# A recurrent-memory and gated-layer kernel: operand a transposed behind the state matmuls, r double-buffered, y stored from SyncE

### What does this kernel compute?

```python
for t in range(S):                      # B, H, S, D = 4, 8, 768, 40
    y[:, :, t] = einsum('bhd,bhde->bhe', r_t, state)
    Sa = einsum('bhde,bhe->bhd', state, a_t)
    state = state * w_t[:, :, None, :] - einsum('bhd,bhe->bhde', Sa, b_t)
    state = state + einsum('bhd,bhe->bhde', v_t, k_t)
x = y.transpose(0, 2, 1, 3).reshape(B, S, H * D)
# layer 1: gelu(x @ w_in), split in u and v; v normalized, mixed over tokens by w_sg (768x768);
#          x + (u * v) @ w_out
# layer 2: relu(x @ w_in2), a 3-tap convolution over tokens, sigmoid gate, @ w_out2
```

### Which lines change?

TensorE transposes a of unit `u` behind the state matmuls and the transposes of the state of chunk `c`, where it did so ahead of them; the ring of scaled a has 9 places where it had 10. r has two raw buffers with a semaphore each, and is loaded two units ahead where it was one. The four stores of y of every second step are issued by SyncE, between the loads of v and the stores of M, where ScalarE issued them at the end of its step. SyncE waits for one semaphore more before its last load of x.

```diff
-    RE, RA, RN, RK, RR, RV = 12, 10, 9, 12, 2, 2
+    RE, RA, RN, RK, RR, RV = 12, 9, 9, 12, 2, 2
...
-        t.raw_r = sb("raw_r", [P, H, HP])
+        raw_r0 = sb("raw_r0", [P, H, HP])
+        t.raw_r = [raw_r0, sb("raw_r1", [P, H, HP])]
...
-                if ur is not None and ur + 1 < NU:
+                if ur is not None and ur + 2 < NU:
                     sp.wait_ge(r_full, ur + 1)
-                    load_r(ur + 1)
+                    load_r(ur + 2)
                 cv = chunk(s - 1 - LAG)
                 if cv is not None and cv + RV < NC:
                     sp.wait_ge(vt_full, cv + 1)
                     load_v(cv + RV)
+                cy = chunk(s - 1 - LAG - 1)
+                if cy is not None and cy % 2 == 1:
+                    sp.wait_ge(y_done, cy + 1)
+                    for be, bi in SIDES:
+                        rows = x_t[2 * bi + be].rearrange("(h e) s -> e h s", e=D)[:, :, (cy - 1) * C:(cy + 1) * C]
+                        sp.dma_start(rows, y_t[bi * HP:bi * HP + D, :, be, :]).then_inc(gm.x0_out if cy == NC - 1 and bi + be == 0 else y_out, 16)
...
+                    if u == 6:
+                        load_r(1)
...
             sp.wait_ge(gm.x0_out, 16)
+            sp.wait_ge(gm.x_hi, NK)
             load_x(slice(gm.xa, S))
...
-                cy = chunk(s - LAG - 1)
-                if cy is not None and cy % 2 == 1:
-                    act.wait_ge(y_done, cy + 1)
-                    for be, bi in SIDES:
-                        rows = x_t[2 * bi + be].rearrange("(h e) s -> e h s", e=D)[:, :, (cy - 1) * C:(cy + 1) * C]
-                        act.dma_start(rows, y_t[bi * HP:bi * HP + D, :, be, :]).then_inc(gm.x0_out if cy == NC - 1 and bi + be == 0 else y_out, 16)
...
-                    wait_raw(pe, "a", a_in, u)
-                    transposes(p2[:, 0], four(raw["a"][pair % 2], u % 2)).then_inc(a_full, 1)
+
+                    def turn_a():
+                        wait_raw(pe, "a", a_in, u)
+                        transposes(p2[:, 0], four(raw["a"][u // 2 % 2], u % 2)).then_inc(a_full, 1)
+
+                    if c is None:
+                        turn_a()
...
                     last.then_inc(s_full, 1)
                 if c is not None:
+                    if u is not None:
+                        turn_a()
                     pe.wait_ge(x_out, 2 * c + 2)
...
-                    pe.wait_ge(r_in, 32 * (ur + 1))
+                    pe.wait_ge(r_in[ur % 2], 32 * (ur // 2 + 1))
```

More of the change, by code:

```diff
@@ L192, in attention_part @@
         first_in = {n: sem(f"first_in_{n}") for n in "wkba"}
-        r_in = sem("r_in")
+        r_in = [sem(f"r_in{n}") for n in range(2)]
         v_in = [sem(f"v_in{n}") for n in range(RV)]
@@ L312, in load_r @@
                 for be in range(2):
-                    sp.dma_start(raw_r[be * HP:(be + 1) * HP, :, 0:D], rows_of(r, 2 * (v_ % 2) + be, v_ // 2)).then_inc(r_in, 16)
+                    sp.dma_start(raw_r[v_ % 2][be * HP:(be + 1) * HP, :, 0:D], rows_of(r, 2 * (v_ % 2) + be, v_ // 2)).then_inc(r_in[v_ % 2], 16)
             def load_v(c):
@@ L458, in _ @@
                     pool.memset(buf[:, :, :, D:HP], 0.0).then_inc(padded, 1)
-            pool.memset(raw_r[:, :, D:HP], 0.0).then_inc(padded, 1)
+            for buf in raw_r:
+                pool.memset(buf[:, :, D:HP], 0.0).then_inc(padded, 1)
             pool.memset(ident[:], 0.0).then_inc(const_step, 1)
@@ L755, in _ @@
             pe.wait_ge(mask_step, 5)
-            pe.wait_ge(padded, 9)
+            pe.wait_ge(padded, 10)
             def transposes(bank, tiles):
@@ L888, in _ @@
                         pe.wait_ge(s_out, c + 1)
-                    transposes(p1[:, 1], [raw_r[:, 2 * h:2 * h + 2].rearrange("p x d -> p (x d)") for h in range(4)]).then_inc(r_full, 1)
+                    transposes(p1[:, 1], [raw_r[ur % 2][:, 2 * h:2 * h + 2].rearrange("p x d -> p (x d)") for h in range(4)]).then_inc(r_full, 1)
                 if u is not None:
```

### What does the profiler show before the change?

How to read it: one execution, slowest core, us unless ns; L and a number is a source line. 1 busy time by engine, 2 the same in 40 slices (tenths; PEclk the granted TensorE clock), 3 DMA queues, 4 the chain that set the end, 5 groups by cost and what they waited for, 6 DMA issues and landing times.

```text
span 843.0 us, 26664 instructions
## 1 busy us (share of the span) xinstructions
PE 778.6 (92%) x11685; PEld 723.1 (86%) x11685; DVE 533.6 (63%) x802; ACT 395.7 (47%) x545; POOL 298.4 (35%) x548
## 2 busy tenths in 40 slices
PE   5868998899998898898899999999999999999998
PEld 4757887788888786777788999999999999999998
DVE  5995775687787665433458479524795347853485
ACT  2223443445354345454555177711877127671285
POOL 5288883680780888850011200212003020030200
PEclk9897998999999999989999999999999999999999
DMA  8996655666756557347160010100101001100001
GB/s 112 146 134 95 121 103 111 119 107 125 123 95 128 94 118 142 63 90 162 36 200 1 1 39 19 47 1 1 38 20 48 1 1 38 48 19 1 1 1 47
DMA packets 242975, 58.89 MB, mean 70 GB/s; under 512 B 229392, under 2 KB 239020, under 8 KB 242860
## 3 DMA queue, kind: packets, MB, share of 16 engines
q1 hardware_dynamic: 195148, 48.34, 29.2%
q10 hardware_dynamic: 47712, 8.85, 6.5%
HBM read 43.01 MB, written 14.16 MB: 68 GB/s over the span
## 4 chain that ended last, share of the span: by engine, by line
PE 50%; POOL 27%; DMA 7%; SPq 6%; issue 5%; DVE 3%; ACT 2%; ACTq 0%; POOLq 0%; DVEq 0%
PE p L1128 42%; POOL t_pair L501 9%; POOL t_half L498 8%; POOL t_half L501 5%; POOL prod L498 5%; PE p L1220 3%; PE p L760 2%; SPq L412 2%; DMA t_pair<-m_scratch 1%; DMA stage<-in_moe_w_sg_dram 1%; SPq L318 1%; DMA t_pair<-m_more 1%; SPq L286 1%; SPq L377 1%; DMA t_scratch<-t_pair 1%
## 5 line engine op out<-in xcount | busy, mean ns | idle before, releaser
L1443 POOL TENSOR_TENSOR big<-stage,big 128x1024 fp32r<-128x1024 f32 x12 | 28.8, 2397 | 252.3 <-DVE stage L1383 252.3
L1128 PE MATMUL p<-xs,w 128*128 128x384 f32 x560 | 110.1, 335 | 0.0
L1128 PE MATMUL p<-wsg_hi,big 128*128 128x384 f32 x384 | 98.6, 335 | 2.0 <-ACT stage L1282 1.7
L1128 PEld LDWEIGHTS p<-xs,w 128*128 128x128 f32 x560 | 98.5, 188 | 0.3
L498 POOL TENSOR_TENSOR t_half<-t_pair 128x30 f32<-128x30 f32 (+14 forms) x120 | 65.7, 547 | 68.8 <-DMA t_pair<-m_more 38.1
L1128 PE MATMUL p<-wo,big 128*128 128x320 f32 x576 | 87.3, 309 | 0.0
L1128 PEld LDWEIGHTS p<-wo,big 128*128 128x128 f32 x576 | 85.3, 188 | 1.2 <-issue 1.2
L501 POOL TENSOR_TENSOR t_pair<-t_pair,t_half 128x30 f32<-128x30 f32 (+14 forms) x120 | 71.7, 597 | 9.4
L535 ACT ACTIVATE x_sb<-p 32x320 f32<-32x320 f32 x48 | 20.5, 428 | 114.5 <-PE p L827 87.1
L1128 PEld LDWEIGHTS p<-wsg_hi,big 128*128 128x128 f32 x384 | 69.6, 188 | 3.0 <-ACT stage L1282 2.4
L1292 ACT ACTIVATE big<-tmp 128x768 fp32r<-128x768 f32 x16 | 13.6, 848 | 95.5 <-DVE tmp L1403 95.5
(11 more groups left out here) (160 smaller groups left out, 1738.3 us busy)
## 6 DMA issues: line engine op xcount, KB each, us to landing
raw_r<-in_r_dram SPq DMA_DIRECT2D x48, 80.0 KB, 3.6
x_scratch<-y_t ACTq DMA_DIRECT2D x48, 80.0 KB
vp<-in_v_dram SPq DMA_DIRECT2D x88, 40.0 KB, 2.5
out_dram<-stage SPq DMA_DIRECT2D x11, 320.0 KB, 2.3
stage<-in_moe_w_sg_dram SPq DMA_DIRECT2D x6, 384.0 KB, 4.7
tmp<-x_scratch SPq DMA_DIRECT2D x3, 768.0 KB, 4.5
raw_b<-in_b_dram SPq DMA_DIRECT2D x24, 80.0 KB
stage<-in_b_dram SPq DMA_DIRECT2D x20, 80.0 KB, 3.1
```

Source lines behind the costliest of these rows:

```text
L1128: last = pe.matmul(out_of(p, half), l, r, start=step == 0 and first, stop=step == steps - 1 and not part)
L1443: pool.tensor_tensor(dst, src, hi.bitcast(F32), ALU.subtract).then_inc(sem_, 1)
```

### How long did it take before?

| | before |
|---|---|
| median of 3 (lowest to highest) | 847.01 us (845.07 to 849.92) |
| profiled execution: its own time / its span | 844.78 us / 843.0 us |
| granted TensorE clock, mean | 0.964 |
| PE busy | 778.6 us (92%) |
| DVE busy | 533.6 us (63%) |
| ACT busy | 395.7 us (47%) |
| POOL busy | 298.4 us (35%) |
| chain that ended last, by engine | PE 50%, POOL 27%, DMA 7%, SPq 6%, issue 5% |

### What did the forecast say?

The recurrence was taken as bound by waits through GpSimd's elimination and SyncE at set closings, with TensorE leading in the last steps. Terms: -3 - 0.5 + 3.8 + 2 = +2.3 us on 847.0, so 849.3 us, range 842 to 855.

### Faster or slower?

The edit cost 1.0% of the run time.

The changed kernel takes 850.84 us (median of 18 executions, 846.25 to 856.94). The kernel before, timed as often beside it, takes 842.17 us (839.54 to 849.92). The ratio is 1.0105, 95% interval 1.0083 to 1.0127: slower by 1.05%, about 8.8 us. The profiled execution spans 849.0 us, against 843.0 us.

What follows compares the result with a forecast made beforehand.

Steps and rivals of the forecast that it cites:

- The direction: Whole kernel: leaning slower, +2.3 us on 847.0; slower by over 0.5% had chance 0.35, within 0.5% had 0.45.
- The gain of r: Close of the last set of four, after which TensorE leads: its wait for r goes, -3 us.
- The waits of r in the middle steps: TensorE's waits for r while GpSimd's elimination sets the pace: removing them gains nothing; all waits for r total 6.7 us.
- a turned behind the state: Recurrence steps: state matmuls start some 0.5 us earlier, VectorE gets a later, off the chain: 0 to -1 us.
- ScalarE's relief: The four issues of y leave ScalarE, which idles there: 0 us.
- The last two closings: Last two sets: y's issues precede T's store, TensorE waits for w_sg behind it; 1.9 us each, +3.8 us.
- The middle closings: Sets of four: SyncE's waiting for GpSimd absorbs most of y's issuing; +1.3 us, perhaps once more, +2 us in all.
- The way to the other side: Middle steps: TensorE's pace, not GpSimd's, sets them; 13 us less 5.8 added, 840 us; faster by over 0.5%: 0.2.

### Why the forecast of "a little slower" had the right sign, and where its sum was too small

The main cause: SyncE's time for issuing y's stores, 1.7 to 3.3 us for each group of four, stands in the stream that also issues the store of T (the inverted matrices) where a set of units closes, the loads of T, and the parts of w_sg; and the transfers right behind the stores on that queue come about 1.2 us later still. Moving y's stores alone made the kernel slower (853.78 us, ratio 1.0128). With a and r changed and y left on ScalarE it was faster (838.48 us, ratio 0.9954). Between that and the changed kernel (1.0105) lie 1.5%, 12.7 us, and they are the price of the stores' new place. With SyncE only waiting for y at the same places and ScalarE storing it, the kernel took 839.21 us (ratio 0.9975), so it is mainly the stores in SyncE's stream, and not the waits ahead of them, that cost.

- **The direction** was right, and so was the chain that it was read from: the closings of the sets run through SyncE, and the issues fall in the odd iterations, which are the ones that close. The size was not: a loss of 2.3 us was forecast, with "within 0.5%" as the likeliest outcome (0.45), and the loss is 8.7 us, 1.05%. That the forecast of 849.3 us lies only 1.5 us from the measured 850.84 is chance: the kernel before came out at 842.17 us over 18 executions, not at the 847.01 of the first three, and that made up for most of the missing loss.

- **The gain of r, put at 3 us,** fits in size. It was expected only where TensorE leads, behind the last closing of a set of four. With y left on ScalarE the kernel gained 3.9 us (interval 1.2 to 6.7) from a and r together. In the traces the stretch from that closing to the next went from 46.0 to 43.7 us, but the one from the last closing to the last y also went from 39.5 to 36.4 us, where there had been no wait for r. The waits of r in the middle steps were put at nothing, since GpSimd sets the pace there; the last closing of a set of four stood at 310.9 us against 311.4, a point that varies by 3 us from trace to trace.

- **a turned behind the state, put at 0 to 1 us:** a's share of the 3.9 us was not run apart and stays open.

- **ScalarE's relief, put at nothing:** no run contradicts it; with the stores moved alone the kernel only lost.

- **The last two closings, put at 1.9 us each,** is the term that was mis-sized. The place was right: the distance between the closings at 357 and 383 us grew from 25.5 to 27.7 us. But the stores of the last four groups cost 9.3 us, not 3.8 (ratio 1.0065 with only these on SyncE, 0.9954 with none). The forecast priced the issuing itself and stopped there. It left out what comes behind: at each of the two closings the stores take 1.78 us ahead of T's store, and from T's store to the w_sg part it takes 7.67 and 7.53 us where it took 6.57 and 6.19. Together that is 2.9 and 3.1 us for each closing, and TensorE's waits for these two w_sg parts grew by as much, from 0.46 to 2.79 and from 0.94 to 4.40 us (7.2 us in all against 1.4). They were 0.8 us with y on ScalarE and 1.0 us with SyncE only waiting for y.

  The lower clock comes on top. The stretch from the last closing to the last y, in the kernel before, the changed one, and the one with a and r alone (us; busy us of PE, PEld, DVE, ACT, POOL with counts; granted clock; DMA share; GB/s):

```profile
382.90:422.40 39.50, 33.10 (x1022) 28.36 (x1018) 16.02 (x24) 19.93 (x30) 0.00 (x0) 0.96 0.42 98
```

```profile
386.30:428.50 42.20, 33.64 (x996) 29.03 (x996) 14.99 (x22) 19.21 (x29) 0.00 (x0) 0.88 0.36 83
```

```profile
380.30:416.70 36.40, 32.19 (x1034) 27.54 (x1030) 15.98 (x23) 19.92 (x30) 0.00 (x0) 1.00 0.43 102
```

  The granted clock is 0.96, 0.88 and 1.00. Full speed is the 2.4 GHz level and the half of it, 1.2 GHz, the other. TensorE is busy 32.2 us at 1.00 and 33.6 us at 0.88; as the second stretch holds fewer matmuls, an estimate of what the clock is worth runs from 1.5 us (the difference) to 2.8 us (the mean of one matmul, 33.8 against 31.1 ns, times 1034). The rest of the 5.8 us between the two stretches is waiting. Behind the 4.40 us wait the granted clock was 0.50 from 398.9 to 402.0 us, with TensorE busy, and 1.00 again from 406.0 us on. The Trainium skill ("TensorE: Matmul & The Clock Gate", Part 1) says that the array's clock is halved after it has been idle and comes back after it has been busy; this trace agrees, with the six w_sg transposes at 1.54 us behind the 4.40 us wait and 0.87 us one step later.

- **Iteration 31 of SyncE's stream was left out of the sum.** There SyncE, before it may store y, waits 13.7 us for VectorE, and behind it wait a w_sg part and the load of x. The load went out at 413.95 us instead of 395.43, and TensorE stopped 2.54 us amid the update of the state instead of 0.89. With only this group of stores moved behind the load the stop was 0.34 us and the time 848.91 us (ratio 1.0082, 1.0056 to 1.0108), a difference from the changed kernel that the times can't resolve. As an estimate, the issuing at two closings (3.6 us), the delay behind it (2.4 us), the clock (1.5 to 2.8 us) and the longer stop (1.7 us) make 9.2 to 10.5 us, against the 9.3 us measured for the last four groups.

- **The middle closings, put at 2 us,** came to about 3.4 us (ratio 1.0105 with all groups on SyncE, 1.0065 with the last four), which the intervals don't separate well. SyncE's waiting for GpSimd at the four closings of sets of four, 10.1 us, fell to 4.8, so most of the issuing was absorbed, as reckoned. Not reckoned was the single buffer `y_t`: VectorE waited 11.4 us in three places for the late stores, and TensorE 3.9 us in two for VectorE. With y's stores put behind the closings these waits grew to 33.3 and 18.7 us, and the kernel took 852.01 us (ratio 1.0121), although T's store no longer had them ahead of it.

- **The way to the other side,** that TensorE's pace sets the middle steps and 13 us come back, did not happen: a and r together brought 3.9 us.

The Trainium skill ("DMA: Bandwidth & Descriptors", "Issuing engines are not separate DMA queues") says that issuing DMAs from several engines saves only the time that a sequencer takes to initiate them, usually small relative to the DMA itself. For a single transfer the runs agree: the load of a w_sg part took 0.49 us to issue and 3.8 us (median) from issue to landing, and the two data queues together moved 57.2 MB before and after, with 3.9 MB gone from one to the other. On what is saved they differ: with the stores on ScalarE, SyncE's T store and loads were also about 1.2 us quicker for each closing, beyond the issuing. And 1.8 us per group, small beside a span of 842 us, cost 12.7 us in all, because it fell on the stream that TensorE's last steps wait for.

### What carries over to other kernels?

Before DMA issues are moved to another engine, add up that engine's issuing time in the stretch where it is on the chain, and then follow what stands behind them in program order to its consumer: here 1.8 us of issuing, and 1.2 us more behind it on the same queue, lengthened a wait of TensorE two loads further on from 0.94 to 4.40 us. A wait put into a stream of issues holds back every later one, also those that have nothing to do with it: here a load of x went out 18.5 us later. A store's place is bounded on both sides, by what it delays and by the buffer that it must free; an engine with idle time between its steps, as ScalarE here, can be the better issuer.

### What did the runs show of the hardware that was not expected?

TensorE stopped after 14 of the 64 matmuls that update the state in the second last step, at the same place in every kernel, with no semaphore that the profile names ("issue"). The stop was 0.89 us in the kernel before and in the one with a and r alone, where the 640 KB load of x had long left, and 0.34 us in the kernel whose load of x stood ahead of y's stores. It was 2.54 us in the changed kernel and 3.37 us in the one in which SyncE only waited for y; in both the loads of x and of a w_sg part went out in the microseconds before:

```profile
411.12 0.82 PE L919 MATMUL p<-vp,kb_n 64*40 64x40 f32 x50 [3.37 <-issue]
```

```profile
408.79 0.69 PE L916 MATMUL p<-vp,kb_n 64*40 64x40 f32 x50 [0.89 <-issue]
```

The page lists a queue of kind "instruction" beside the data queues (92 packets, 1.51 MB, both before and after). In all eight traces one packet of that queue, of 16 KB, starts 2.3 to 2.9 us before TensorE goes on: at 418.16 us in the changed kernel, where the stop lasts from 417.94 to 420.49 us, and at 411.26 us in the kernel before, where it lasts from 413.26 to 414.15 us. Where the stop is short the packet starts 2 us ahead of it, and where it is long at its beginning or within its first microsecond. That TensorE waits there for its own instructions, whose transfer comes later when large loads are under way, fits the place, the sizes and these times. It is argued from them; the page doesn't say whose instructions the queue carries, and no run changed that queue by itself.
